# A fused linear attention, mixture of experts and MLP: token numbers and gates in tiles of their own, the next expert's rows loaded ahead, attention work reordered

### What is the reference?

```python
# linear attention: r, k, v of (2, 8, 768, 48), decay w and bonus u of (8, 48)
for t in range(S):
    cur = einsum('bhd,bhe->bhde', u * kt, vt)
    y[:, :, t] = einsum('bhd,bhde->bhe', rt, state + cur)
    state = w * state + einsum('bhd,bhe->bhde', kt, vt)
x = y as (1536 tokens, 384)
# mixture of experts: 8 experts, hidden 1024, one expert a token, capacity 384
logits = x @ w_gate; e = argmax(logits); gate = softmax(logits)[e]
out = gate * (relu(x @ w1[e]) @ w2[e])
# MLP: hidden 2048
h = out @ w_in
result = (h * clip(h + 3, 0, 6) / 6) @ w_out
```

### What does the change do?

- `gate` and `gate_sum` have a place for each expert, and a new small tile `ids` holds the token numbers. `find_gate` becomes `read_meta`, which copies the numbers, too, and runs one expert ahead. `send_y` reads its row numbers from `ids`.
- `load_xg` moves from GpSimd to SyncE. load_xg(1) is issued behind `load_half(1)`, load_xg(e + 1) behind load_raw2(e) and ahead of load_in(e). It waits for the transposes of expert e - 1 and for its numbers and gates, no longer for the scatters.
- `u_bc` is asked for ahead of the first `tm_in`, and only the second product of tile 0 waits for it.
- `send_x` runs one tile later (n - 6).
- Expert 0's raw weights are issued behind the tiles 9 and 10, ahead of tile 11, and ScalarE splits w1 in its turns 9, 10 and 11. `sum_exp` of the tiles 8 and 9 comes ahead of the first w2 split.
- The inverse of w alone is taken, its powers are squared on all three sides at a time, and this stands between the steps of the table. The weights for `tab_ktm` (`late_weights`) come behind `scale_rk(0)`, and `scale_rk(1)` ahead of `diagonal(0)`.

```diff
@@ -76,8 +76,9 @@
     three = put("three", [P, 1])
-    gate = put("gate", [P, 2, 2])
-    gate_sum = put("gate_sum", [P, 2, 2])
+    gate = put("gate", [P, E, 2])
+    gate_sum = put("gate_sum", [P, E, 2])
+    ids = put("ids", [P, E, 2], I32)
     lg_sb = put("lg_sb", [P, NT, E])
@@ -321,6 +322,7 @@
         l2_done = sem("l2_done")
+        ids_done = sem("ids_done")
         gate_added = sem("gate_added")
@@ -441,10 +443,25 @@
+            def load_xg(e):
+                if e == 1:
+                    sp.wait_ge(x_sent_a, 16 * NA)
+                    sp.wait_ge(x_sent_b, 16 * NA)
+                else:
+                    if e == 2:
+                        sp.wait_ge(half_turned, 2)
+                    else:
+                        sp.wait_ge(xg_turned, e - 2)
+                    sp.wait_ge(ids_done, e)
+                    sp.wait_ge(gate_added, e)
+                sp.dma_start(xg[e % 2][:, :, :], slots_of[e, 0:MAIN, :].rearrange("(m p) n -> p m n", p=P)
+                             ).then_inc(ld_xg[e % 2], 16)
             load_dm(0)
+            sp.dma_start(u_bc[:, :], u_row[0, :].partition_broadcast(P)).then_inc(s_u, 16)
             load_tm(0)
             load_dm(1)
-            sp.dma_start(u_bc[:, :], u_row[0, :].partition_broadcast(P)).then_inc(s_u, 16)
             load_tm(1)
@@ -453,14 +470,19 @@
                     clear_slots((n - 4) // 2)
-            load_raw1(0)
-            load_raw2(0)
+                if n == NT - 3:
+                    load_raw1(0)
+                if n == NT - 2:
+                    load_raw2(0)
             load_half(0)
             load_half(1)
+            load_xg(1)
             for e in range(1, E):
                 load_raw2(e)
+                if e + 1 < E:
+                    load_xg(e + 1)
                 load_in(e)
@@ -605,6 +627,8 @@
                 pool.wait_ge(rk_done, n + 1)
+                if n == 0:
+                    pool.wait_ge(s_u, 16)
                 nc.gpsimd.tensor_tensor(rku[:, :], rk[:, :], u_bc[:, :], ALU.mult).then_inc(rku_done, 1)
@@ -620,7 +644,6 @@
-            pool.wait_ge(s_u, 16)
             products(0)
@@ -633,36 +656,23 @@
                     nc.gpsimd.memset(fill[:, :, D:D + 1].bitcast(I32), NOWHERE).then_inc(s_fill, 1)
-                if n >= 5:
-                    send_x(n - 5)
-            for n in range(NT - 5, NT):
+                if n >= 6:
+                    send_x(n - 6)
+            for n in range(NT - 6, NT):
                 send_x(n)
+                pool.wait_ge(ids_done, m + 1 if e == 0 else e + 2)
                 pool.wait_ge(y_gated, 2 * e + m + 1)
                     out=y_dram[:, :], in_=y_sb[:, m, :], in_offset=None,
-                    out_offset=bass.IndirectOffsetOnAxis(ap=xg[e % 2][:, m, D:D + 1].bitcast(I32), axis=0),
+                    out_offset=bass.IndirectOffsetOnAxis(ap=ids[:, e, m:m + 1], axis=0),
                     bounds_check=TOK - 1, oob_is_err=False).then_inc(y_sent[m], 16)
-            def load_xg(e):
-                if e == 1:
-                    pool.wait_ge(x_sent_a, 16 * NA)
-                    pool.wait_ge(x_sent_b, 16 * NA)
-                else:
-                    for m in range(2):
-                        pool.wait_ge(y_sent[m], 16 * (e - 1))
-                pool.dma_start(xg[e % 2][:, :, :], slots_of[e, 0:MAIN, :].rearrange("(m p) n -> p m n", p=P)
-                               ).then_inc(ld_xg[e % 2], 16)
-            load_xg(1)
             for e in range(E):
                     send_y(e, m)
-                if e + 2 < E:
-                    load_xg(e + 2)
@@ -778,7 +788,7 @@
                 nc.scalar.activation(y_sb[:, m, :], ps[:, out_bank(e, m), 0:D], ACT.Copy,
-                                     scale=gate[:, e % 2, m:m + 1]).then_inc(y_gated, 1)
+                                     scale=gate[:, e, m:m + 1]).then_inc(y_gated, 1)
@@ -807,15 +817,15 @@
                     sum_exp((n - 4) // 2)
-                if 8 <= n < 8 + DC:
-                    w1_split_hi(0, n - 8)
+                if n >= NT - DC:
+                    w1_split_hi(0, n - (NT - DC))
             weigh_v(NT - 1)
+            sum_exp(C - 2)
             w2_split_hi(0, 0)
             move_lg(NT - 2)
-            sum_exp(C - 2)
             move_xt(NT - 1)
@@ -929,21 +939,21 @@
             nc.vector.tensor_scalar(wpow[:, 1, 0, :], wcol[:, :], WMIN, WMAX, ALU.max, ALU.min).then_inc(s_pow, 1)
-            for i in range(1, 8):
-                dve.wait_ge(s_pow, i)
-                nc.vector.tensor_tensor(wpow[:, 1, i, :], wpow[:, 1, i - 1, :], wpow[:, 1, i - 1, :], ALU.mult
-                                        ).then_inc(s_pow, 1)
-            dve.wait_ge(s_pow, 8)
+            dve.wait_ge(s_pow, 1)
             for side in (0, 2):
-                nc.vector.reciprocal(wpow[:, side, 0:6, :], wpow[:, 1, 0:6, :]).then_inc(s_inv, 1)
-            dve.wait_ge(s_inv, 1)
+                nc.vector.reciprocal(wpow[:, side, 0, :], wpow[:, 1, 0, :]).then_inc(s_inv, 1)
+            dve.wait_ge(s_inv, 2)
+            nc.vector.tensor_tensor(wpow[:, :, 1, :], wpow[:, :, 0, :], wpow[:, :, 0, :], ALU.mult).then_inc(s_pow, 1)
             nc.vector.tensor_copy(tab_r[:, :, ANCHOR - 1:ANCHOR], wpow[:, 0, 0, :].unsqueeze(2)).then_inc(s_mid, 1)
             nc.vector.tensor_copy(tab_k[:, :, ANCHOR:ANCHOR + 1], wpow[:, 0, 0, :].unsqueeze(2)).then_inc(s_mid, 1)
-            dve.wait_ge(s_inv, 2)
-            dve.wait_ge(s_mid, 4)
             for i in range(6):
                 n = 2 ** i
-                if i > 0:
+                dve.wait_ge(s_pow, i + 2)
+                nc.vector.tensor_tensor(wpow[:, :, i + 2, :], wpow[:, :, i + 1, :], wpow[:, :, i + 1, :], ALU.mult
+                                        ).then_inc(s_pow, 1)
+                if i == 0:
+                    dve.wait_ge(s_mid, 4)
+                else:
                     dve.wait_ge(s_right, i)
@@ -955,8 +965,12 @@
             dve.wait_ge(s_left, 6)
-            nc.vector.tensor_tensor(y_t[:, :, :], tab_k, wpow[:, 1, 7, :].unsqueeze(2).to_broadcast([PD, PAIRS, P]),
-                                    ALU.mult).then_inc(s_late, 1)
+            dve.wait_ge(s_pow, 8)
+            def late_weights():
+                nc.vector.tensor_tensor(y_t[:, :, :], tab_k, wpow[:, 1, 7, :].unsqueeze(2).to_broadcast([PD, PAIRS, P]),
+                                        ALU.mult).then_inc(s_late, 1)
@@ -1096,14 +1110,13 @@
-            def find_gate(e, ms, count):
-                if e >= 2:
-                    dve.wait_ge(y_gated, 2 * (e - 1))
-                nc.vector.tensor_scalar(gate_sum[:, e % 2, ms], xg[e % 2][:, ms, D + 1], 1e-9, None, ALU.add
+            def read_meta(e, ms, count):
+                nc.vector.tensor_copy(ids[:, e, ms], xg[e % 2][:, ms, D].bitcast(I32)).then_inc(ids_done, 1)
+                nc.vector.tensor_scalar(gate_sum[:, e, ms], xg[e % 2][:, ms, D + 1], 1e-9, None, ALU.add
                                         ).then_inc(gate_added, 1)
                 dve.wait_ge(gate_added, count)
-                nc.vector.reciprocal(gate[:, e % 2, ms], gate_sum[:, e % 2, ms]).then_inc(gate_done, 1)
+                nc.vector.reciprocal(gate[:, e, ms], gate_sum[:, e, ms]).then_inc(gate_done, 1)
@@ -1124,6 +1137,8 @@
             scale_rk(0)
+            late_weights()
+            scale_rk(1)
             for n in range(NT):
@@ -1133,7 +1148,7 @@
                     choose((n - 4) // 2)
-                if n < NT - 1:
+                if 1 <= n < NT - 1:
                     scale_rk(n + 1)
@@ -1152,7 +1167,7 @@
             dve.wait_ge(ld_xg0[0], 16)
-            find_gate(0, slice(0, 1), 1)
+            read_meta(0, slice(0, 1), 1)
             for f in range(3, 5):
@@ -1162,9 +1177,11 @@
             dve.wait_ge(ld_xg0[1], 16)
-            find_gate(0, slice(1, 2), 2)
+            read_meta(0, slice(1, 2), 2)
             half_lo(0, 1)
             w1_split_lo(1, 0)
+            dve.wait_ge(ld_xg[1], 16)
+            read_meta(1, slice(0, 2), 3)
             x_split_lo(1)
@@ -1179,8 +1196,8 @@
                     w2_split_lo(e, f)
-                dve.wait_ge(ld_xg[e % 2], 16 * ((e + 1) // 2))
-                find_gate(e, slice(0, 2), e + 2)
+                dve.wait_ge(ld_xg[(e + 1) % 2], 16 * ((e + 2) // 2))
+                read_meta(e + 1, slice(0, 2), e + 3)
                 x_split_lo(e + 1)
@@ -1192,8 +1209,6 @@
             half_lo(LAST, 0)
-            dve.wait_ge(ld_xg[LAST % 2], 16 * ((LAST + 1) // 2))
-            find_gate(LAST, slice(0, 2), LAST + 2)
             in_split_lo(LAST)
```

### Where does the old version spend its time?

One profiled execution on the slowest core, in us unless ns is written; L12 is line 12 of the kernel. 1 busy time (PEld: TensorE's weight loads), 2 busy tenths in 40 slices (PEclk: granted clock), 3 DMA queues, 4 the chain that ended last, 5 costly groups with the idle time before them and its releaser, 6 DMA issues.

```text
span 484.0 us, 7374 instructions
## 1 busy us (share of the span) xinstructions
PE 435.7 (90%) x2798; PEld 373.5 (77%) x2798; DVE 248.8 (51%) x491; ACT 212.4 (44%) x481; POOL 81.0 (17%) x92
## 2 busy tenths in 40 slices
PE   5799859988897978889799899999999999999994
PEld 2688748767797978879797778888788887788883
DVE  6887855555777666465655742334322233332222
ACT  1466335725556555455554732224422224322221
POOL 4977931330110212011010000000000000000000
PEclk9899786999999999899999999999999999999998
DMA  8999691163666545656564420000100000100001
GB/s 232 273 316 304 210 336 67 66 226 129 228 241 205 203 163 201 203 179 223 198 231 153 130 79 0 1 0 0 66 1 0 0 1 21 46 1 1 0 0 69
DMA packets 27577, 60.55 MB, mean 125 GB/s; under 512 B 2333, under 2 KB 17720, under 8 KB 27538
## 3 DMA queue, kind: packets, MB, share of 16 engines
q1 hardware_dynamic: 24962, 52.53, 33.0%
q0 software_dynamic: 2576, 7.50, 4.4%
HBM read 49.77 MB, written 11.04 MB: 126 GB/s over the span
## 4 chain that ended last, share of the span: by engine, by line
PE 63%; DMA 16%; POOL 6%; issue 5%; DVE 4%; ACT 3%; SPq 0%; POOLq 0%; ACTq 0%
PE ps L1482 18%; PE ps L1484 18%; PE ps L1483 18%; DMA y_dram<-y_sb,xg 7%; DMA xg<-xs_dram 5%; PE ps L1509 3%; POOL rk L604 2%; POOL rku L608 2%; DMA raw<-in_w 2%; PE ps L1545 1%; DMA u_bc<-in_u_row 1%; ACT dv L712 1%; POOL kt_sc L597 1%; DMA x_stage<-y_dram 1%; ACT y_sb L780 1%
## 5 line engine op out<-in xcount | busy, mean ns | idle before, releaser
L1213 DVE SCALAR_TENSOR_TENSOR u_sb<-t_sb,ps 128x512 f32<-128x512 f32 x48 | 32.9, 687 | 121.9 <-ACT t_sb L876 121.8
L876 ACT ACTIVATE t_sb<-ps,three 128x512 f32<-128x512 f32 x48 | 33.0, 688 | 117.3 <-PE ps L1484 117.2
L1482 PE MATMUL ps<-h_hi,w_hi 128*128 128x512 f32 x144 | 57.5, 399 | 0.9 <-DVE h_lo L1219 0.8
L1484 PE MATMUL ps<-h_hi,w_lo 128*128 128x512 f32 x144 | 56.8, 395 | 0.0
L1482 PE MATMUL ps<-x_hi,win_hi 128*128 128x512 f32 x144 | 56.7, 394 | 0.0
L1483 PE MATMUL ps<-x_lo,win_hi 128*128 128x512 f32 x144 | 56.3, 391 | 0.0
L1484 PE MATMUL ps<-x_hi,win_lo 128*128 128x512 f32 x144 | 56.2, 390 | 0.0
L1483 PE MATMUL ps<-h_lo,w_hi 128*128 128x512 f32 x144 | 56.0, 389 | 0.0
L1482 PE MATMUL ps<-w_hi,h_hi 128*128 128x384 f32 x128 | 46.2, 361 | 1.8 <-DVE h_lo L1094 1.7
L1483 PE MATMUL ps<-w_lo,h_hi 128*128 128x384 f32 x128 | 45.0, 352 | 0.0
L1484 PE MATMUL ps<-w_hi,h_lo 128*128 128x384 f32 x128 | 45.0, 351 | 0.0
(11 more groups left out here) (140 smaller groups left out, 826.9 us busy)
## 6 DMA issues: line engine op xcount, KB each, us to landing
raw<-in_w SPq DMA_DIRECT2D x16, 1536.0 KB, 8.5
tm_in<-in_krv_tm SPq DMA_DIRECT2D x12, 576.0 KB, 8.2
dm_in<-in_rk_dm SPq DMA_DIRECT2D x12, 448.0 KB, 9.6
xs_dram<-fill SPq DMA_DIRECT2D x2, 1544.0 KB, 9.9
raw_in<-in_w_in SPq DMA_DIRECT2D x8, 384.0 KB, 3.0
raw<-in_w_out SPq DMA_DIRECT2D x2, 1536.0 KB, 8.9
xg<-xs_dram POOLq DMA_DIRECT2D x7, 386.0 KB, 3.6
x_stage<-y_dram SPq DMA_DIRECT2D x3, 768.0 KB, 4.6
```

Source lines behind the costliest of these rows:

```text
L876: nc.scalar.activation(t_sb[n % 2][:, :], ps[:, 3 + n % 3, :], ACT.Relu, bias=three[:, 0:1]).then_inc(t_done, 1)
L1213: nc.vector.scalar_tensor_tensor(out=u_sb[n % 2][:, :], in0=t_sb[n % 2][:, :], scalar=6.0, in1=ps[:, 3 + n % 3, :], op0=ALU.min, op1=ALU.m ...
L1482: mm(o, a_hi, b_hi, start=first, stop=False)
L1484: return mm(o, a_lo, b_hi, start=False, stop=last)
```

### How long did it take before?

| | us |
| --- | --- |
| median of 3 runs | 483.77 |
| lowest and highest | 481.13, 490.71 |
| the profiled execution | 485.81 |
| its span, first to last instruction | 484.0 |
| around the span | 1.8 |
| mean granted clock of TensorE | 0.96 |

### What did the forecast say?

TensorE, busy 90% of the span, was taken as bound by waits and the slow clock behind them; experts 22.6 and attention 9.0 less took 485.81 profiled to 454.2, less 2.0 for the median: 452.2 us, range 445 to 463.

### Faster or slower?

Run time went down by 4.5%.

The changed kernel takes 460.19 us (median of 4 runs, 458.77 to 461.50) where the kernel before takes 482.58 in the same comparison (4 runs). The ratio is 0.955 with a 95% interval from 0.9507 to 0.9593: faster. Forecast were 452.2 us and a range from 445 to 463; the time lies in the range, 8.0 us above the point and outside the forecast's own 447.5 to 457.5. A ratio leaves out runs that stand over 1.5% above the fastest of the same kernel. The profiled execution took 460.54 us against 485.81, so 25.27 us less, where 31.6 were forecast.

The account below looks back on a forecast made before the run.

Parts of the forecast that it names:

- the forecast's own 447.5 to 457.5: Whole kernel: the range belonging to the main forecast of 452.2 us itself, with chance 0.62.
- The experts: Expert periods: six xg waits (16.7 us) and slow clock (6.4) go, copies cost 0.5; 22.6 us less.
- w2 never bound: Expert w2 loads: cover 1.2 us, no wait taken; the half expert gain rival had w2 bind, 463 us, chance 0.07.
- The added copies: VectorE in the experts: nine tiny copies, bounds 0 and 1.8 us, taken as 0.5 us.
- The start: First tiles: earlier broadcast lets the second tile's scores start 2 us sooner, of which 0.4 us is kept.
- tile 5 holds the start: Attention start: tile 5's tokens, awaited until 32.71, keep later tiles from following, leaving 0.4 of 2.0 us.
- Tiles 7 to 11: Attention: both stalls and their slow clock go; four tiles take 24.5 us instead of 36.06, gain 11.6.
- the price of the first scatter: GpSimd's 3.15 us before the first scatter: comes again one tile later, about 1.0 us of it remaining.
- What is late next: Attention's end: tile 11's tokens queue behind weights; TensorE waits 2.5 us plus 0.5 for slower clock, bounds 1.6 and 10.
- it lies beside the wait of 2.5 and is not added: ScalarE before y_t of the last tile: a weight copy and two exponentials, 1.6 us, counted as hidden by TensorE's wait.
- The sum: Whole kernel: attention 9.0 us less and experts 22.6 less, 31.6 in all.
- the last tiles starve: Rival on the attention's end: weights' 10.0 us of DMA delays the last two tiles; attention keeps 2 of 9, 459 us, chance 0.17.

Follow-up runs that it names:

- the run of 454.74: Changed kernel with the broadcast of u back behind the second dm_in and the scatters in turn n-5 again, repeated; 454.74 us, ratio 0.9385.
- the scaling back: Changed kernel with the scaling of tile 1 back behind the mask of tile 0, broadcast still first; 459.70 us, ratio 0.9567.
- n-5 alone: Changed kernel with only the scatters of token rows issued in turn n-5 again, broadcast still first; 457.18 us, ratio 0.9431.
- ScalarE's order back: Changed kernel with the broadcast back and ScalarE's last turns in the order of before; 456.72 us; with the second scaling back too, 457.47 us.
- the run of 453.67: Changed kernel with the broadcast of u back behind the second dm_in and the scatters in turn n-5 again, first time; 453.67 us, ratio 0.9368.

### Why was the prediction right, and where it was wrong?

**The experts: right.** Forecast 22.6 us less, measured 24.3 between the first product of expert 1 and the last expert (24.45 less the 0.13 that were there already), and 21.1 by the run of that part alone. The waits are gone, the slow clock with them, SyncE's queue is no obstacle, w2 never bound. The period is 17.48 for the 17.7 counted, some 1.3 us over six experts. The added copies, 0.5 us in the sum, show in no wait. These two make up the 1.7 us between forecast and trace.

**The start: this step failed.** The sum had 0.4 us less, with bounds from 2.3 less to 0.5 more; it was 6.16 more at tile 7. The step read: "The broadcast then lands one load of 590 KB earlier, which at the 302 GB/s of a full queue is 2.0 us, so I let the second tile's scores start 2 us sooner." It priced the broadcast by its bytes and looked at who waits for it. It didn't ask at what rate the queue moves while the broadcast runs at its head, nor name what stands behind it: the first token tile, the second `dm_in`, and VectorE's scaling of the second tile, which the same change had put ahead of `diagonal(0)`.

In the first 16 us the changed kernel moved 8 x 163 + 8 x 221 = 3.07 MB, the kernel before 8 x 207 + 8 x 262 = 3.75, and with the broadcast back (the run of 454.74) it was 8 x 209 + 8 x 306 = 4.12. So 0.68 MB are missing against before and 1.05 against the same kernel with the broadcast in its old place, 2.3 and 3.5 us at 302 GB/s. That is about what the tokens of tile 5 are late (3.38 us) and the scores of tile 4 (3.87). The step's other half, that tile 5 holds the start, was right, and so the loss went through to it. (The share that it read as 1.01 to 1.03 in each window is 0.96 to 1.05 over all of them.) The other 2.3 of the 6.16 us come behind tile 4, most of them in the slow window from 39.27 to 46.16, and aren't shown to be the broadcast's: windows like them stand in traces with the broadcast back, too (0.59 from 35.40 to 43.70, 0.75 from 34.91 to 41.87 in the run of 454.74), and tile 7 starts anywhere from 43.9 to 50.3 in those, from 48.6 to 52.0 with the broadcast first.

The runs price the broadcast at 4 us or more by the time (456.01 and 455.39 against 460.19; 5.1 and 6.4 by the ratios). A row that could have warned was in the trace of before, though weakly, since there the broadcast stood behind three loads: from 6 to 8 us, with the broadcast in the queue, it moved 248 GB/s, where the 2 us ahead had 345.

**Tiles 7 to 11: the sum right, its parts not.** Forecast 24.5 us for four tiles, measured 23.92 (75.92 - 52.00), before 36.06. ScalarE's first w1 copy (70.78) has no wait for its load, as forecast. But the 1.0 us kept in the sum for the first scatter isn't there. The reading as "the price of the first scatter, which then comes again one tile later" is refuted: with n-6 it has 0.17 or 0.18 us of idle before it in all eight traces, with n-5 3.0 to 3.3 in all six (the kernel before, the experts alone, and four more). It belongs to the place, not to the scatter.

**What is late next: the mechanism right, its size short.** The turn of the first half did wait for tile 11's tokens, its products, scatters 4 and 5 and the load, in this order. The chain was forecast at 2.9 + 1.3 + 2.85 + 2.2 from a landing at 68. It was 3.11 (74.19 to 77.30), 1.31 to scatter 5, 2.78 to SyncE's issue, 3.36 for the load; only the last term was short, by 1.2, as 2.2 came from no row of that load. That tile 11 landed at 74.19 and not at 68 goes with the late start (69.81 in the first run with the broadcast back). TensorE's wait for the load was 0.36, because it had stood 2.74 for `y_t` of tile 10 before; from the scores of tile 11 to the turn it took 8.87 for a forecast of 4.95 + 3.0 = 7.95.

The rule of the Trainium skill that was cited, *DMA: Bandwidth & Descriptors*, queues, rings and completion order (one issuer's row is taken in ring order), fits: behind the weights the tokens of tile 11 needed 13.3 us in the changed kernel and 11.2 with the broadcast back, ahead of them 4.3.

**Behind the turn: left out of the sum, and it cost 1.93 us.** The step "it lies beside the wait of 2.5 and is not added" was about ScalarE's order, 1.6 us. With the slow clock it is hidden indeed (in the trace with the order put back `y_t` of tile 11 comes 4.70 us behind the turn with and without it), but then the slow clock itself lengthens the two products that `y_t` waits for, each of 1.08 us to 1.95 or 1.68. At the full clock the order shows: in the run of 454.74 `y_t` of tile 11 starts without idle at 80.14, and TensorE waits 1.43 us for it. The three other changed traces that have the full clock there show 1.22, 1.42 and 1.44. So at the full clock most of the 1.6 us that the sum left out is on the path; what putting the order back gives there wasn't run.

**The sum.** Forecast for the attention: 0.4 + 11.6 - 3.0 = 9.0 less. Measured: -6.16 + 12.14 - 3.92 - 1.93 = 0.13 less. Two edits stand behind most of the losses, by the runs' medians: the broadcast (4.2 and 4.8 us), and the scatters one turn later (3 us with the broadcast first, 0.65 to 2.3 with it back, which isn't settled; their shares overlap). Without these two edits the attention gives about what was forecast: 461.19 for the experts alone less 453.67 or 454.74, 6.5 to 7.5 us by the medians, 9.5 to 10.3 by the ratios.

That the time fell in the range is in part luck. The experts' 22.6 us were right for the right reason. Of the attention's 9.0 nothing came in the profiles, and the range reached that far up only for rivals. The nearest, *the last tiles starve* at 459, has the number but only part of the cause: tile 11's tokens did land late, but the four tiles took what was forecast, and the largest loss stood at the start, which no rival named.

### What carries over to other kernels?

Price a transfer that you move forward not by its bytes but by what the queue moves while it runs, and list all that then lands behind it; a stretch in which the queue is busy but moves less than usual is the sign. A scatter, a weight copy or a load that is moved by one turn has two ends: look who gets it sooner, and also which later transfer waits for it. Where two edits pull against each other, the windows of the whole stretch hide it; cut at the same events in both kernels, and the loss stands in one of them.

### What did the runs show of the hardware?

**A broadcast at the head of the queue.** 128 copies of one row of 1.5 KB, 192 KB in all. Issued behind the first `dm_in` alone: 105, 104 and 71 GB/s from 4 to 6 us (the changed kernel, the scaling back, n-5 alone). Issued behind three loads of tiles: 345 in the kernel before, 317 to 356 in the ten other traces. In that place the 2 us behind, from 6 to 8, move 207 to 253 GB/s, where the kernels with the broadcast first move 303 to 337 by then, so it doesn't come free there either. From 4 to 6 us the changed kernel has 118 packets, 103 of them under 2 KB, at a share of 0.90; with the broadcast back there are 172, 19 of them under 2 KB, at 0.99. By these rows a packet kept one of the 16 engines busy for 0.24 us in the one and 0.18 in the other (an estimate: 16 x 2 us x share / packets), though the first carry 1.8 KB on average and the others 4.0. What makes them slow, the one source row or the small size, wasn't tried.

**Two stalls that no semaphore explains.** GpSimd's, of 3.0 to 3.3 us before the first scatter with n-5. And ScalarE's, of 2.34 to 2.49 us before `y_t` of tile 10, in five of the eight traces with n-6 (the changed kernel, both of the broadcast back, the scaling back, ScalarE's order back) and in none of the six with n-5. Beside ScalarE's stall the DMA view of 77 to 82 us in the changed kernel shows one packet of instructions among the scatters (packets, MB, their share of the 16 engines' time):

```profile
q0 software_dynamic: 167, 0.57, 30.2%
q8 instruction: 1, 0.02, 1.2%
```

and beside GpSimd's, from 37 to 42 us in the run of 453.67:

```profile
q8 instruction: 1, 0.02, 1.5%
q14 instruction: 2, 0.02, 1.4%
```

That both are waits for code is one reading and not shown; no run moved the code without moving the work. The Trainium skill, *Runtime: NRT & Kernel Launch*, instruction fetch mechanics, has such a fetch mostly hidden; here such a packet lies near each stall, but a trace has 24 on queue 8 and 15 on queue 14, and most have no stall beside them.

**The start varies.** Two executions of one kernel (the broadcast back) had the turn of the first half at 80.24 and 78.12 us and spans of 457.5 and 452.7. A price under 1 us isn't read from single profiles of this kernel.
